# Attention and two MLPs on one core: scores of two pairs in one run from the third tile on, and new orders for the first tiles

**Trace summary.** One profiled execution on the slowest core, in us unless ns is written; L12 is line 12 of the kernel. 1 busy time (PEld: TensorE's weight loads), 2 busy tenths in 40 slices (PEclk: granted clock), 3 DMA queues, 4 the chain that ended last, 5 costly groups with the idle time before them and its releaser, 6 DMA issues.

```text
span 724.7 us, 12599 instructions
## 1 busy us (share of the span) xinstructions
PE 713.3 (98%) x4556; PEld 632.9 (87%) x4556; DVE 367.8 (51%) x863; ACT 336.0 (46%) x780; POOL 362.4 (50%) x267
## 2 busy tenths in 40 slices
PE   7999999999999999999999999999999999999998
PEld 6888888787788889999989999889999889999986
DVE  5765565447755643713355444544563442366324
ACT  5864533543433343452544643564554364355332
POOL 4651222236654472852377723767775374268221
PEclk9999999999999999999999999999999999999999
DMA  9845787861121310200011100021110005001302
GB/s 339 291 145 171 227 250 227 243 198 53 35 73 46 115 59 0 87 29 0 1 59 58 59 30 1 1 89 58 59 59 1 1 3 173 1 1 68 108 1 88
DMA packets 42185, 63.49 MB, mean 88 GB/s; under 512 B 3472, under 2 KB 20240, under 8 KB 42128
## 3 DMA queue, kind: packets, MB, share of 16 engines
q1 hardware_dynamic: 41696, 62.27, 26.6%
q10 hardware_dynamic: 432, 0.46, 0.2%
HBM read 48.56 MB, written 14.16 MB: 87 GB/s over the span
## 4 chain that ended last, share of the span: by engine, by line
PE 93%; DVE 4%; POOL 2%; issue 1%; ACT 1%; DVEq 0%; POOLq 0%; ACTq 0%
PE wide L850 27%; PE bank L830 24%; PE wide L801 10%; PE wide L731 10%; PE wide L783 10%; PE bank L731 4%; PE bank L702 2%; PE wide L670 2%; PE bank L783 2%; POOL prob L1418 1%; DVE w L1117 1%; PE bank L679 1%; POOL ws L1410 1%; DVE part_in L1359 0%; DVE x_sum L1190 0%
## 5 line engine op out<-in xcount | busy, mean ns | idle before, releaser
L850 PE MATMUL wide<-w4s,gT 128*128 128x512 f32 x864 | 205.6, 391 | 0.0
L1410 POOL TENSOR_TENSOR gT<-g,gT 128x384 fp32r<-128x384 f32 x96 | 111.6, 1173 | 175.1 <-ACT gT L867 175.1
L850 PEld LDWEIGHTS wide<-w4s,gT 128*128 128x128 f32 x864 | 161.3, 188 | 32.1 <-POOL gT L1410 0.5
L830 PE MATMUL bank<-yT,w3s 128*128 128x384 f32 x1008 | 183.6, 336 | 0.0
L830 PEld LDWEIGHTS bank<-yT,w3s 128*128 128x128 f32 x1008 | 177.1, 188 | 4.1 <-DVE g L1351 0.3
L1333 DVE TENSOR_TENSOR pu<-bank,pu 128x384 f32<-128x384 f32 x72 | 40.1, 557 | 174.4 <-PE bank L830 172.6
L1043 ACT ACTIVATE g_sq<-g_sq,half 128x384 f32<-128x384 f32 x96 | 58.9, 616 | 85.5 <-DVE g_sq L1345 83.4
L731 PE MATMUL wide<-xT,w 128*128 128x512 f32 (+1 forms) x456 | 91.5, 354 | 0.8 <-DVE h L1172 0.8
L1418 POOL TENSOR_TENSOR prob<-prob,row_inv 128x512 f32<-128x512 f32 x36 | 38.7, 1077 | 101.4 <-DVE row_inv L1158 101.4
L731 PEld LDWEIGHTS wide<-xT,w 128*128 128x128 f32 x456 | 73.9, 189 | 12.9 <-DVE h L1172 1.2
L872 ACT ACTIVATE prob<-prob,neg_max 128x128 f32<-128x128 f32 x144 | 55.9, 391 | 55.1 <-DVE neg_max L1133 55.1
(11 more groups left out here) (94 smaller groups left out, 800.2 us busy)
## 6 DMA issues: line engine op xcount, KB each, us to landing
v<-v_dram SPq DMA_DIRECT2D x36, 256.0 KB, 4.5
raw<-w_dram SPq DMA_DIRECT2D x16, 512.0 KB, 3.5
p_dram<-flat SPq DMA_DIRECT2D x12, 512.0 KB, 3.1
pT<-p_dram SPq DMA_DIRECT2D x48, 128.0 KB, 4.4
h<-moe_w_dram SPq DMA_DIRECT2D x12, 384.0 KB, 7.3
k<-k_dram SPq DMA_DIRECT2D x16, 288.0 KB, 5.8
wr<-moe_w_dram SPq DMA_DIRECT2D x18, 256.0 KB, 3.3
q<-q_dram SPq DMA_DIRECT2D x16, 256.0 KB, 6.2
```

The lines of the kernel that those rows point to most:

```text
L830: mm = pe.matmul(bank[:, 0:MTOK], w3s[j % HALF_F][:, wp, W_OF[m], kc * P:(kc + 1) * P], yT[:, m, yp, kc, :], start=(m in (0, 1, 3) and kc ...
L850: mm = pe.matmul(acc4[b], gT[:, k, gp, tb * P:(tb + 1) * P], w4s[pair_f(g) % HALF_F][:, wp, f, :], start=(first and x == 0), stop=(last an ...
L1410: return pool.tensor_tensor(dst, src, high.bitcast(F32), ALU.subtract)
```

**Old kernel.**

| what | value |
|---|---|
| median of 3 runs | 727.61 us (726.51 to 728.15) |
| profiled execution, its time | 726.53 us |
| its span | 724.7 us |
| TensorE matmul busy | 713.3 us (98%), 4556 instructions |
| VectorE, ScalarE, GpSimd busy | 367.8, 336.0, 362.4 us |
| the chain that ended last | TensorE 93%, VectorE 4%, GpSimd 2% |
| granted clock of TensorE | full speed throughout |

**Computes.**

```python
def _attn_ref(q, k, v):                  # (4, 8, 576, 64) each, window 64
    scores = scale * np.matmul(q, k.transpose(0, 1, 3, 2))
    mask = (rel >= 0) & (rel < window)
    scores = np.where(mask, scores, -1000000000.0)
    scores = scores - np.max(scores, axis=-1, keepdims=True)
    attn = np.exp(scores)
    attn = attn / (np.sum(attn, axis=-1, keepdims=True) + 1e-09)
    return np.matmul(attn, v)

def _moe_ref(x, w1, w2, w3, w_out):      # x: 2304 x 512, w: 512 x 768
    h = np.maximum(np.maximum(x @ w1, x @ w2), x @ w3)
    return (h @ w_out)

def _moe2_ref(x, w_in, w_out):           # w_in: 512 x 2048
    h = x @ w_in
    g = np.where(h >= 1, h, np.where(h <= -1, 0.0, (h + 1) ** 2 / 4))
    return (g @ w_out)
```

**Modification.** From pair 8 on the score of an odd pair, and its loads of k and q, take the place of the even pair before it. So every second visit of TensorE to attention holds two scores in one run and then values, and the visits between hold values alone. The values, the maxima, the exponents, the normalising and the turning keep places of their own for each pair. The rest is order: the lists of the first tiles on every engine but TensorE, and the offsets of the later ones, also those of the work at the end of this part (`AT_END`, left out below). q0, q1 and mask0 are loaded by ScalarE's queue, so that their place in SyncE's list has no effect. No instruction is added or left out.

```diff
--- before.py
+++ after.py
@@ -139,8 +139,8 @@
 
 FIRST = {
     "SP": """
-        k0 q0 k1 mask0 v1 q1 k2 q3 q2 v3 w0 k3 v0 w1 k4 q4 v2 w2 w3 k5 q5 w5 w4 w6 w7 k6 q6 k7 q7 v4 v6 v5 v7
-        k8 w8 q8 v9 v11 v8 w9 w10 v10 w11 k9 q9 v12 v13 k10 q10
+        q0 k0 k1 mask0 q1 v1 q3 k2 q2 v3 w0 k3 v0 w1 k4 q4 v2 w2 w3 k5 q5 w5 w4 w6 q7 w7 k6 q6 k7 v4 v6 v5 w8
+        v7 q8 v9 k8 v11 v8 w9 w10 v10 w11 k9 v13 q9 v12 k10 q10
     """,
     "PE": """
         turn12 score0 turn2 score1 turn2 score2 turn10 probs0 score3 values0 probs1 score4 values1 probs2
@@ -148,16 +148,16 @@
         group5 values4 score6 group6 probs6 group7 probs7 group8 score7 values5 group9 group10 probs8 group11
     """,
     "ACT": """
-        exp0 exp1 exp2 x_hi0 exp3 x_hi1 w_hi3 x_hi2 exp4 x_hi3 w_hi5 exp5 group0 group1 p4 group2 group3 exp6
-        p5 group4 exp7 group5 x_hi4 exp8 p6 exp9 p7 w_hi9 w_hi10 x_hi5 exp10 w_hi11 p8 exp11
+        exp0 exp1 exp2 x_hi0 exp3 x_hi1 x_hi2 w_hi3 exp4 x_hi3 w_hi5 exp5 group0 group1 p4 group2 group3 exp6
+        p5 group4 exp7 group5 x_hi4 exp8 p6 exp9 p7 w_hi9 w_hi10 x_hi5 w_hi11 exp10 p8 exp11
     """,
     "DVE": """
         max0 invert0 max1 max2 invert1 p0 max3 p1 x_lo0 invert2 w_lo0 invert3 max4 x_lo1 p2 w_lo1 p3 x_lo2
-        w_lo2 max5 x_lo3 w_lo3 invert4 w_lo5 max6 invert5 max7 w_lo7 invert6 invert7 x_lo4 max8 group6 max9
-        group7 invert8 group8 w_lo8 invert9 max10 x_lo5 group9 max11 group10 w_lo11
+        w_lo2 max5 x_lo3 invert4 w_lo3 w_lo5 max6 invert5 max7 w_lo7 invert6 invert7 max8 x_lo4 group6 max9
+        group7 invert8 w_lo8 group8 invert9 max10 max11 x_lo5 group9 group10 w_lo11
     """,
     "POOL": """
-        norm0 norm1 w_hi0 norm2 w_hi1 w_hi2 norm3 w_hi4 w_hi6 norm4 w_lo4 norm5 w_hi7 w_lo6 norm6 norm7 w_hi8
+        norm0 norm1 w_hi0 norm2 w_hi1 w_hi2 norm3 w_hi4 norm4 w_lo4 norm5 w_hi7 w_hi6 w_lo6 norm6 norm7 w_hi8
         norm8 w_lo9 norm9 w_lo10
     """,
 }
@@ -165,30 +165,30 @@
 LOADED_BY_ACT = "q0 mask0 q1"
 GROUP = [0.53 if n == 1 else 1.0 for n in PIECES]
 LAYER1_AT = [GROUPS * sum(GROUP[:t]) for t in range(L1_TILES)]
-SPREAD = {1: (1.91, 1.19), 2: (2.50, 5.90)}
+SPREAD = {1: (1.91, 1.19), 2: (2.47, 5.90)}
 LEAD = {1: 2, 2: 2, 3: 2, 4: 2}
-LAG = {1: (2.77, 1.06), 2: (0.38, 4.75), 3: (2.83, 0.27), 4: (9.75, 2.61)}
+LAG = {1: (2.77, 1.25), 2: (1.58, 2.50), 3: (1.24, -0.06), 4: (9.75, 2.63)}
 AROUND = {
-    "SP": {"k": ("score", -3.27), "q": ("score", -7.89), "v": ("values", -3.39), "send": ("values", -3.48), "back": ("values", -1.15)},
+    "SP": {"k": ("score", -3.05), "q": ("score", -8.31), "v": ("values", -3.42), "send": ("values", -3.66), "back": ("values", -1.88)},
     "PE": {"score": ("score", -0.11), "probs": ("probs", -0.94), "values": ("values", -0.06)},
-    "ACT": {"exp": ("score", 0.13), "p": ("probs", -0.08), "x_hi": ("values", 0.38)},
-    "DVE": {"max": ("score", 0.54), "invert": ("score", 1.28), "turned": ("values", -2.20), "x_lo": ("values", 1.50)},
-    "POOL": {"norm": ("score", 0.96)},
+    "ACT": {"exp": ("score", 0.19), "p": ("probs", -0.38), "x_hi": ("values", 0.38)},
+    "DVE": {"max": ("score", 0.38), "invert": ("score", 1.41), "turned": ("values", -2.32), "x_lo": ("values", 1.50)},
+    "POOL": {"norm": ("score", 0.98)},
 }
 
-STEP_APART = 0.57
+STEP_APART = 0.55
 
 
 AT_END = {
...
 }
 OF_PAIRS = ("k", "q", "score", "turned", "send", "back", "values", "x_hi", "x_lo")
-GROUP_AT = {"PE": 0.09, "ACT": 1.43, "DVE": 1.92}
+GROUP_AT = {"PE": 0.09, "ACT": 1.74, "DVE": 1.92}
 
 
 def spot(n):
@@ -207,6 +207,8 @@
 
     n, part = (i, 0) if kind in OF_PAIRS else (PAIR_OF[i], STEP[i][2])
     if near == "score":
+        if kind in ("score", "k", "q") and n >= BY_DVE:
+            n -= n % 2
         return spot(n - LEAD[n // PAIRS]) + STEP_APART * part
     return spot(n) - (LAG[n // PAIRS][part] if near == "probs" else 0)
```

More of the change, by code:

```diff
@@ L177 @@
+    "POOL": {"norm": ("score", 0.98)},
 }
-STEP_APART = 0.57
+STEP_APART = 0.55
 AT_END = {
[L183 to L188, removed]
+    "SP": (("raw", 0, 2.21), ("raw", 1, 3.69)),
+    "ACT": (("part_hi", 0, 9.32), ("part_hi", 1, 11.58), ("ws_hi", 0, 14.86), ("part_hi", 2, 14.96), ("part_hi", 3, 14.41),
+            ("part_hi", 4, 15.66), ("part_hi", 5, 19.80), ("part_hi", 6, 16.39)),
+    "DVE": (("ws_sum", 0, 13.25), ("part_sum", 0, 12.33), ("part_sum", 1, 12.06), ("part_sum", 2, 14.92), ("part_sum", 3, 14.78),
+            ("part_lo", 4, 16.67), ("part_lo", 5, 18.76), ("part_lo", 6, 18.34)),
+    "POOL": (("part_lo", 0, 8.71), ("part_lo", 1, 9.12), ("ws_lo", 0, 17.41), ("part_lo", 2, 18.01), ("part_lo", 3, 16.01)),
```

**Estimate beforehand.** TensorE, busy for 98% of the span, was taken to bound the kernel. Savings of 1.0 + 0.7 = 1.7 us from 727.6 us gave 725.9 us, range 724.0 to 727.8.

**After the run.** Change in run time: +0.53%.

The changed kernel took 730.19 us (median of 6 runs, 729.53 to 732.57), the kernel before 726.72 us beside it (6 runs, 725.75 to 728.15). The ratio is 1.0053, with a 95% interval of 1.0033 to 1.0074.

What follows compares the result with a forecast made beforehand.

Steps and rivals of the forecast that it cites:

- Fewer score runs: TensorE from pair 8 on: twelve score runs become six, each saving about 0.17 us, together 1.0 us on the path.
- The new first lists: First tiles: norm4 before w_hi6 on GpSimd, max8 before x_lo4 on VectorE, saving 0.7 us of TensorE's two waits (1.7 us).
- The 0.82 us wait: TensorE's wait for VectorE near the end of this part: only offsets moved about it, so nothing was counted.
- The rival: Pairs from 8 on: six values runs each wait 0.5 us for probabilities, 3.0 us lost, 728.9 us; slower had chance 0.12.

**Why the prediction was wrong.**

The prediction was 725.9 us, 0.2% faster than the 727.6 us that it started from; the kernel took 730.19 us against 726.72 us for the kernel before, 0.5% slower.

**The main cause.** Two moves at the end of VectorE's list make the loss: one group's maximum ahead of two sums of x, and another group's ahead of one low part of x. They come from new offsets in the table `AT_END`, which the diff above leaves out (part_sum 2 and 3 from 14.61 and 14.27 to 14.92 and 14.78, part_lo 5 from 17.86 to 18.76). With these two moves alone in the kernel before, the time was 1.0054 times that of before (1.0035 to 1.0073); the whole change measured 1.0053 (1.0033 to 1.0074). The last part of layer 1 runs in periods, for each of which VectorE makes sums of weights, ScalarE copies weights and sums, and GpSimd makes their low parts. The two moves free a PSUM tile sooner, so that TensorE no longer waits 0.82 us for it near 180 us. With the two moves alone its products for the last part of layer 1 started 1.09 us sooner (184.62 against 185.71 us), but VectorE's own chain is no shorter: its sums of weights began at 188.48 us against 188.39 us. ScalarE copies those products and then feeds GpSimd (its copies of the second period's weights began at 189.40 us against 190.48 us), so GpSimd's low parts of these weights come sooner too (190.10 against 191.18 us), and now run beside four sums of weights on VectorE. The kernel before had finished these sums at 191.35 us, where GpSimd had started at 191.18 us. In the changed kernel they take 5.15 us beside GpSimd, in place of 1.50 us; they stand in VectorE's list ahead of the addition that TensorE needs, and TensorE waits 3.58 us.

**That the collision is the mechanism** is shown from its other side: with GpSimd held back until the sums were done, and every order of the change kept, each sum took 0.42 us, the 3.58 us wait was gone, and the time was 0.9985 times that of before (0.9971 to 0.9999). With the sums moved behind the additions instead, three of the four were still 0.96 to 2.44 us long beside GpSimd, but no longer ahead of the needed addition, and the ratio was 1.0013. In the kernel before, VectorE's additions of one PSUM and one SBUF operand took 0.69 us beside GpSimd (at 192.76 us, with GpSimd busy from 191.18 us), and its maxima, of one PSUM and one SBUF operand too, took 0.68 us both beside GpSimd (at 182.72 us) and with GpSimd idle (at 187.79 us), while the sums have both operands in SBUF. The Trainium skill, "SBUF — State Buffer", section "Who interferes with whom", states that a VectorE instruction with two SBUF inputs contends with a GpSimd instruction that reads SBUF, and that one with at most one SBUF input outside the two-port modes does not. The trace agrees on both halves: 0.42 us became 0.95 to 2.45 us for the one, and 0.68 us stayed 0.68 us for the other.

The kernel before already showed the slowing. Two low parts of x of the same shape, with both operands in SBUF, one beside GpSimd and one with GpSimd idle (VectorE, then GpSimd, kernel before):

```profile
183.32 2.82 DVE L1117 TENSOR_TENSOR xp<-x_sum,xp 128x1024 fp32r<-128x1024 f32 x1
...
186.66 1.21 DVE L1117 TENSOR_TENSOR xp<-x_raw,xp 128x1024 fp32r<-128x1024 f32 x1
```

```profile
178.33 6.72 POOL L1410 TENSOR_TENSOR xp<-x_sum,xp 128x1024 fp32r<-128x1024 f32 x2
```

So what VectorE's sums would cost beside GpSimd could be estimated from that trace, had one asked what would come to run side by side.

**The clock added to it.** Behind the long wait TensorE's clock fell. Stretches of the changed kernel: from and to, length, the busy times of TensorE, its weight loads, VectorE, ScalarE and GpSimd, and then the granted clock, the DMA share and GB/s:

```profile
196.00:198.00 2.00, 0.00 (x0) 0.00 (x0) 1.97 (x3) 0.86 (x1) 2.00 (x2) 1.00 0.01 3
198.00:200.00 2.00, 1.52 (x5) 1.20 (x6) 1.03 (x2) 0.20 (x1) 2.00 (x3) 0.85 0.88 257
200.00:202.00 2.00, 2.00 (x6) 1.58 (x5) 1.21 (x3) 0.00 (x0) 1.27 (x1) 0.50 0.01 3
202.00:204.00 2.00, 2.00 (x8) 1.60 (x8) 0.91 (x3) 0.60 (x1) 0.00 (x0) 0.79 0.69 206
```

A granted clock of 0.50 is the level of 1.2 GHz. What is missing from 1.00 in these stretches is worth 2 x (0.15 + 0.50 + 0.21) = 1.7 us of work at full clock. The matmuls say the same: the 24 behind the wait took 7.36 us, where 24 of their size at full clock took 5.60 us. So the new wait cost 3.6 us and then 1.7 us, less 1.1 us for the wait of 0.82 us that it replaced with its restart, and 0.3 us for one for GpSimd's weights that it covered: 3.9 us. With the two moves alone the product behind the second period's first 18 matmuls started 3.58 us later than in the kernel before (203.47 against 199.89 us), and the medians differ by 3.6 us. The clock's share varies: in the four profiles with a wait of 3.5 to 3.6 us here, that of the changed kernel among them, these 24 matmuls took 7.09 to 8.64 us.

**Step by step.**

- *Fewer score runs save 6 x 0.17 = 1.0 us on the path.* Right in the profiles: a run of two took 1.91 us against 2 x 1.03 us, which makes 6 x 0.15 = 0.9 us, and over the first five such runs TensorE gained 0.68 us in the changed kernel and 0.60 us with the pairing alone. The median of the kernel with the pairing alone was 1.0002 times that of before (0.9987 to 1.0017), an interval that is too wide to show 0.12%. The Trainium skill, "TensorEngine Tiling (Array Packing)", section "Key Properties", states that a change of the tiling mode drains TensorE; a switch less at 0.15 us agrees with that, though no run here separates the drain from another fixed cost of a run.
- *The new first lists save 0.7 us of two waits.* Wrong: the waits were 0.80 and 0.92 us against 0.73 and 0.97 us. A move of one instruction in GpSimd's and one in VectorE's list was taken for a gain on the path without following what ended those waits: at the second, the normalised probabilities were replaced by ScalarE's copy of the turned ones, which came as late.
- *The 0.82 us wait has only offsets moved about it; nothing is counted.* This is the step that failed. The offsets changed the order of VectorE's list at two places, took away the 0.82 us wait and opened one of 3.58 us; where nothing was counted, these two moves alone cost 3.6 us (731.34 against 727.72 us).
- *The rival: six waits of 0.5 us for the probabilities on their way through DRAM, 728.9 us.* It named the right sign, but by a way that did not lose the time. With the pairing alone no such wait was over 0.2 us. The profiled execution of the changed kernel has one, of 2.09 us before the values of pair 16, and its clock fell behind it too, so that the values took 1.80 us in place of 1.15 us and a group 3.90 us in place of 3.02 us. Its granted clock was 0.70 and then 0.50 from 144 to 148 us. But there was no such wait at these values in the profiles of the changed kernel with only the third period's sums moved and with only GpSimd held, whose transfers stand in the same order; the profiles of the kernels with pairing show at most 0.5 us elsewhere, at one visit or two. So it is not in every execution, and the loss stands without it: with the pairing undone and the new orders kept, this wait was 0.56 us and the ratio 1.0051.

**What stays open.** Why the return of pair 16's probabilities was late in that one execution; a profile each is too little to put it down to the raw loads, the earlier send of pair 17 or chance. And whether the pairing gains its 0.9 us in the median.

**What to carry to other kernels.**

A wait of TensorE for another engine also sets when the engines behind TensorE start; before one removes it, one should look some 10 us on, at what will then run side by side. VectorE instructions with two SBUF operands should not stand in front of a critical addition at the time at which GpSimd works on SBUF; a short hold of GpSimd can be the cheaper wait. And where a change is a table of offsets, the orders before and after should be written out and compared engine by engine: two moved instructions outweighed here everything that the change was described by.

**What was not expected of the hardware.**

- A VectorE sum of 128x256 f32 with both operands in SBUF took 0.42 us alone and 0.95 to 2.45 us beside GpSimd, and the profile shows this as busy time of VectorE, not as a wait: from 192 to 197 us of the changed kernel VectorE was busy for 4.97 us, and it worked on three sums that take 0.42 us each alone.
- TensorE's granted clock fell to 0.50, the 1.2 GHz level, behind an idle time of 2.09 us that followed a score run, and at those of 3.5 to 3.6 us. It stayed at 1.00, the 2.4 GHz level, through one of 1.61 us and one of 1.42 us.
- A run of 32 matmuls of 64x64 tiles costs 0.15 us more than the same matmuls appended to a run of their kind.
